# GpSimd works out positions and weights of mixture 2's rows, and mixture 2's first rows are requested one slot sooner

### What does this kernel compute?

```python
def _moe_ref(x, w_gate, w1, w2):
    ...
    expert_idx = np.argmax(logits, axis=1)
    ...
        h = np.maximum(xe @ w1[e], 0.0)
        out[mask] = gate_w[mask, None] * (h @ w2[e])
    ...

def _moe2_ref(x, w_gate, w_noise, noise, w1, w2):
    logits = x @ w_gate
    noise_scale = np.log1p(np.exp(x @ w_noise))
    noisy_logits = logits + noise_scale * noise
    top2 = np.argpartition(-noisy_logits, 2, axis=1)[:, :2]
    top2_l = np.take_along_axis(noisy_logits, top2, axis=1)
    top2_l = top2_l - top2_l.max(-1, keepdims=True)
    top2_w = np.exp(top2_l)
    top2_w /= top2_w.sum(-1, keepdims=True) + 1e-09
    ...
            h = np.maximum(x[mask] @ w1[e], 0.0)
            out[mask] += top2_w[mask, k, None] * (h @ w2[e])
    ...

def reference(**kwargs):
    ...
    x = attn_out.reshape(B * S, D)                 # 14336 rows of 192
    x = _moe_ref(x=x, **moe_kwargs)                # 8 experts, F = 1024
    return _moe2_ref(x=x, **moe2_kwargs)
```

### Which lines change?

VectorE's `place` goes. ScalarE copies the ranks from PSUM into a ring (`take_ranks`); VectorE keeps the reciprocal of the weights' sum (`share_of`) and writes the chosen experts and their one-hot rows into rings of eight as well. GpSimd works out weights and positions in `store_rows`, with nine small operations and a count, `r_placed`, that it waits for between them. VectorE notes at the start of an expert's last slot instead of behind it whether expert 0 has enough rows (`note_late`), with the ranks of the slot before. SyncE requests mixture 2's first rows when one store fewer has landed, and VectorE turns and splits them before it makes the tables. TensorE counts the rows of the experts with two products.

```diff
--- before.py
+++ after.py
@@ -41,7 +41,7 @@
 ROW = META + D
 MAX_SLOTS = [(N * k + E * SLOT) // SLOT for k in (1, 2)]
 PAIRS = F // (2 * P)
-NO_EXPERT = float(1 << 15)
+NO_EXPERT = float(1 << 20)
 RING = 8
 SENT = 32 * SUBS
 EARLY_AT = list(range(4, CHUNKS - 1))
...
         top, top_at = sb("top", [P, SUBS, 8]), sb("top_at", [P, SUBS, 8], mybir.dt.uint32)
-        chosen = sb("chosen", [P, 2, SUBS])
-        hot, both = sb("hot", [P, 2, SUBS, E]), sb("both", [P, SUBS, E], bf16)
-        dm, e2, den = sb("dm", [P, SUBS]), sb("e2", [P, SUBS]), sb("den", [P, SUBS])
+        chosen = sb("chosen", [P, RING, 2, SUBS])
+        hot, both = sb("hot", [P, RING, 2, SUBS, E]), sb("both", [P, SUBS, E], bf16)
+        ranks = sb("ranks", [P, RING, SUBS, E])
+        e2, share = sb("e2", [P, RING, SUBS]), sb("share", [P, RING, SUBS])
+        dm, den = sb("dm", [P, SUBS]), sb("den", [P, SUBS])
         kept = sb("kept", [P, SUBS])
         at = sb("at", [P, 2, SUBS, E])
         posf = sb("posf", [P, 2, SUBS])
+        wt1 = sb("wt1", [P, SUBS, E])
+        at4, at2 = sb("at4", [P, 2, SUBS, 4]), sb("at2", [P, 2, SUBS, 2])
         pos = sb("pos", [P, RING, 2, SUBS], i32)
...
@@ -375,7 +380,7 @@
                 else:
                     sp_.wait_ge(late_ready, PARTS[0])
                     missing = sp_.value_load(late[0:1, 0:1], min_val=0, max_val=1)
-                    sooner = sp_.value_load(one[0][0:1, C_TOTAL + 1:C_TOTAL + 2], min_val=N // SLOT - 1, max_val=MAX_SLOTS[0])
+                    sooner = sp_.value_load(one[0][0:1, C_TOTAL + 1:C_TOTAL + 2], min_val=N // SLOT - 2, max_val=MAX_SLOTS[0])
                     until((scattered2[0], ((sooner + 1) // 2 + missing) * SENT), (scattered2[1], (sooner // 2 + missing) * SENT),
                           (captured[0], first_total + 1), (x_turned[0], first_total + 1))
...
@@ -604,8 +609,14 @@
 
                 def gap_exp(s):
                     act.wait_ge(r_gap_ready, s + 1)
-                    act.wait_ge(r_pos_ready, s)
-                    nc.scalar.activation(e2[:], dm[:], ACT.Exp).then_inc(r_exped, 1)
+                    act.wait_ge(row_free, s)
+                    nc.scalar.activation(e2[:, bass.ds(s % RING, 1), :].rearrange("p o a -> p (o a)"), dm[:], ACT.Exp).then_inc(r_exped, 1)
+
+                def take_ranks(s):
+                    act.wait_ge(r_rank_done, s + 1)
+                    act.wait_ge(row_free, s)
+                    nc.scalar.activation(ranks[:, bass.ds(s % RING, 1)].rearrange("p o a e -> p (o a e)"), bank[7][:, 0:SUBS * E],
...
@@ -638,6 +649,8 @@
                         for p in range(PAIRS - 1):
                             act.wait_ge(l2_done[m], PAIRS * s + p + 1)
                             split_w2_h(PART0[m] + e + 1, p)
+                    if m == 0:
+                        take_ranks(s)
                     weigh_y(s)
                     if last:
...
@@ -855,15 +871,13 @@
                 before_e = t_cum[:, turn, zero:end]
                 link(V.scalar_tensor_tensor(t_word[:, 0:parts], before_e[:, 0:parts], float(WORD), slots, ALU.mult, ALU.add))
                 V.tensor_scalar(one[m][:, 0:parts], t_word[:, 0:parts], -1.0, None, ALU.add)
-                V.tensor_scalar(one[m][:, C_TOTAL + 1:C_TOTAL + 2], before_e[:, parts:parts + 1], -1.0, None, ALU.add)
+                V.tensor_scalar(one[m][:, C_TOTAL + 1:C_TOTAL + 2], before_e[:, parts:parts + 1], -2.0, None, ALU.add)
                 V.tensor_copy(one[m][:, C_TOTAL:C_TOTAL + 1], before_e[:, parts:parts + 1]).then_inc(tables_ready[m], 1)
                 return link
 
             for m in range(2):
                 if m == 0:
                     place_first(CHUNKS - 1, last_chunk)
-                else:
-                    tables(m)
...
@@ -926,49 +940,45 @@
 
                 def mark_two(s, link):
 
-                    link(V.tensor_tensor(chosen[:], top_at[:, :, 0:2].rearrange("p a k -> p k a"),
-                                         bc(kept[:].unsqueeze(1), [P, 2, SUBS]), ALU.add))
-                    link(V.tensor_tensor(hot[:], bc(expert[:].unsqueeze(1).unsqueeze(1), [P, 2, SUBS, E]),
-                                         bc(chosen[:].unsqueeze(3), [P, 2, SUBS, E]), ALU.is_equal))
-                    link(V.tensor_tensor(both[:], hot[:, 0], hot[:, 1], ALU.add))
-                    V.tensor_tensor(count2[:, 1, :], count2[:, 0, :], both[:, 0, :], ALU.add).then_inc(r_mask_ready, 1)
-
-                def place(s, link):
-
-                    dve.wait_ge(r_exped, s + 1)
-                    for a in range(SUBS):
-                        V.scalar_tensor_tensor(wt2[:, a, :], hot[:, 1, a, :], e2[:, a:a + 1], hot[:, 0, a, :], ALU.mult, ALU.add)
-                    link(V.tensor_scalar(den[:], e2[:], 1.0, 1e-9, ALU.add, ALU.add))
-                    dve.wait_ge(r_rank_done, s + 1)
-                    ranks = bank[7][:, 0:SUBS * E].rearrange("p (a e) -> p a e", a=SUBS)
-                    V.tensor_tensor(at[:], bc(ranks.unsqueeze(1), [P, 2, SUBS, E]), hot[:], ALU.mult)
-                    V.reciprocal(den[:], den[:])
+                    dve.wait_ge(r_rank_done, s)
                     link(V.tensor_tensor(count2[:, 0, :], count2[:, 1, :], both[:, 1, :], ALU.add))
                     dve.wait_ge(row_free, s)
                     r = bass.ds(s % RING, 1)
-                    V.reduce_sum(posf[:], at[:], AX.X)
-                    link(V.tensor_tensor(row[:, r, :, WEIGHTS:WEIGHTS + E].rearrange("p o a e -> p (o a) e"), wt2[:],
-                                         bc(den[:].unsqueeze(2), [P, SUBS, E]), ALU.mult))
-                    V.scalar_tensor_tensor(pos[:, r].rearrange("p o k a -> p (o k) a"), chosen[:], float(CAP), posf[:],
-                                           ALU.mult, ALU.add).then_inc(r_pos_ready, 1)
-                    dve.wait_ge(r_pos_ready, s + 1)
+                    now_chosen = chosen[:, r].rearrange("p o k a -> p (o k) a")
+                    now_hot = hot[:, r].rearrange("p o k a e -> p (o k) a e")
+                    link(V.scalar_tensor_tensor(now_chosen, top_at[:, :, 0:2].rearrange("p a k -> p k a"), float(CAP),
+                                                bc(kept[:].unsqueeze(1), [P, 2, SUBS]), ALU.mult, ALU.add))
+                    link(V.tensor_tensor(now_hot, bc(ecap[:].unsqueeze(1).unsqueeze(1), [P, 2, SUBS, E]),
+                                         bc(now_chosen.unsqueeze(3), [P, 2, SUBS, E]), ALU.is_equal))
+                    link(V.tensor_tensor(both[:], now_hot[:, 0], now_hot[:, 1], ALU.add))
+                    V.tensor_tensor(count2[:, 1, :], count2[:, 0, :], both[:, 0, :], ALU.add).then_inc(r_mask_ready, 1)
+
+                def share_of(s, link):
+
+                    dve.wait_ge(r_exped, s + 1)
+                    r = bass.ds(s % RING, 1)
+                    link(V.tensor_scalar(den[:], e2[:, r].rearrange("p o a -> p (o a)"), 1.0, 1e-9, ALU.add, ALU.add))
+                    V.reciprocal(share[:, r].rearrange("p o a -> p (o a)"), den[:]).then_inc(share_ready, 1)
 
                 def route_last(s, link):
                     add_noise(s, link)
                     find_two(s, link)
                     mark_two(s, link)
-                    place(s, link)
-
-                def note_late():
-                    V.tensor_scalar(late[:], bank[7][0:1, 0:1], float(EARLY_ROWS[1] * SLOT), None, ALU.is_lt).then_inc(late_ready, 1)
-
-                STEPS = [10, 0][m]
+                    share_of(s, link)
+
+                def note_late(s):
+                    dve.wait_ge(ranks_out, s)
+                    V.tensor_scalar(late[:], ranks[0:1, bass.ds((s + RING - 1) % RING, 1), 0, 0:1].rearrange("p o e -> p (o e)"), float(EARLY_ROWS[1] * SLOT), None, ALU.is_lt).then_inc(late_ready, 1)
+
+                STEPS = [9, 0][m]
...
                     if first and m == 0:
                         split_gates_l(e, bass.ds(e % E, 1))
+                    if last and m == 0:
+                        note_late(s)
                     for p in range(PAIRS):
                         if first and (m, p) != (0, 0):
...
                     if m == 0:
-                        place(s, link)
-                        if last:
-                            note_late()
+                        share_of(s, link)
...
                     capture(0)
                     dve.wait_ge(captured[m], 1)
-                if m == 0:
-                    tables(m)
+                tables(m)
                 dve.wait_ge(tables_ready[m], 1)
...
@@ -1177,8 +1184,8 @@
 
             for m in range(2):
                 if m == 1:
-                    pe.wait_ge(r_pos_ready, total + 1)
-                    T.matmul(bank[6][:, 0:E], ones_b[:], count2[:, 0, :], start=True, stop=True).then_inc(counted[m], 1)
+                    T.matmul(bank[6][:, 0:E], ones_b[:], count2[:, 1, :], start=True, stop=False)
+                    T.matmul(bank[6][:, 0:E], ones_b[:], both[:, 1, :], start=False, stop=True).then_inc(counted[m], 1)
```

(39 more changed lines are left out.)

### What does the profiler show before the change?

How to read it: one execution, slowest core, us unless ns; L and a number is a source line. 1 busy time by engine, 2 the same in 40 slices (tenths; PEclk the granted TensorE clock), 3 DMA queues, 4 the chain that set the end, 5 groups by cost and what they waited for, 6 DMA issues and landing times.

```text
span 1895.2 us, 50027 instructions
## 1 busy us (share of the span) xinstructions
PE 1821.9 (96%) x13552; PEld 1765.4 (93%) x13552; DVE 1293.0 (68%) x3748; ACT 876.4 (46%) x1948; POOL 855.3 (45%) x1239
## 2 busy tenths in 40 slices
PE   8978999999999999699999999999999999999997
PEld 6648999999999999699999999999999999999997
DVE  5777888888888888755655655655655656656555
ACT  5554555555555555444444443443433434434443
POOL 4888655554444444433333333333333333333333
PEclk9989999999999999899999999999999999999999
DMA  8635544544444343544444444544544544544443
GB/s 289 229 115 149 131 123 118 135 100 120 112 105 118 93 124 86 137 68 50 77 67 50 81 64 51 93 50 51 93 52 51 93 51 54 90 51 74 70 51 40
DMA packets 503377, 178.02 MB, mean 94 GB/s; under 512 B 441383, under 2 KB 484791, under 8 KB 501047
## 3 DMA queue, kind: packets, MB, share of 16 engines
q1 hardware_dynamic: 452135, 118.55, 29.8%
q0 software_dynamic: 51072, 58.70, 17.0%
q10 hardware_dynamic: 144, 0.49, 0.1%
HBM read 102.10 MB, written 78.07 MB: 95 GB/s over the span
## 4 chain that ended last, share of the span: by engine, by line
PE 83%; DVE 6%; issue 5%; DMA 1%; ACT 1%; SPq 1%; DVEq 1%; ACTq 0%; POOL 0%; POOLq 0%
PE bank L1211 27%; PE bank L1212 12%; PE bank L1192 8%; PE bank L1196 8%; PE bank L1195 8%; PE bank L1193 8%; PE bank L1194 7%; PE bank L1063 2%; DVE h_l L905 2%; PE bank L1139 1%; DVE w1hs L705 1%; SPq L355 1%; DMA blocks<-rows_of_mixture 1%; ACT w1hs L465 1%; DVEq L273 0%
## 5 line engine op out<-in xcount | busy, mean ns | idle before, releaser
L1211 PE MATMUL bank<-w2hl,h_h 128*128 128x384 f32 (+1 forms) x2832 | 850.1, 364 | 25.7 <-DVE h_l L905 25.0
L1212 PE MATMUL bank<-w2hl,h_l 128*128 128x192 f32 (+1 forms) x2832 | 721.3, 255 | 0.0
L905 DVE SCALAR_TENSOR_TENSOR h_l<-bank,h_h 128x512 fp32r<-128x512 f32 x708 | 485.7, 687 | 122.4 <-ACT h_h L601 75.9
L601 ACT ACTIVATE h_h<-bank 128x512 fp32r<-128x512 f32 x708 | 423.3, 598 | 307.3 <-PE bank L1196 298.0
L1211 PEld LDWEIGHTS bank<-w2hl,h_h 128*128 128x128 f32 x2832 | 532.9, 188 | 33.9 <-DVE h_l L905 31.3
L1359 POOL DMA_INDIRECT out<-y,at_c x232 | 363.1, 1565 | 404.7 <-DVE y L900 350.6
L1212 PEld LDWEIGHTS bank<-w2hl,h_l 128*128 128x128 f32 x2832 | 542.1, 191 | 0.0
L1192 PE MATMUL bank<-x_hl,w1hs 128*128 128x256 f32 x1416 | 406.2, 287 | 17.2 <-DVE x_hl L875 17.0
L1195 PE MATMUL bank<-x_hl,w1hs 128*128 128x256 f32 x1416 | 401.7, 284 | 0.0
L1196 PE MATMUL bank<-x_hl,w1hs 128*128 128x256 f32 x1416 | 401.5, 284 | 0.0
L1193 PE MATMUL bank<-x_hl,w1ml 128*128 128x256 f32 x1416 | 400.4, 283 | 0.0
(11 more groups left out here) (197 smaller groups left out, 1487.7 us busy)
## 6 DMA issues: line engine op xcount, KB each, us to landing
blocks<-rows_of_mixture SPq DMA_DIRECT2D x716, 64.0 KB
raw<-in_w_of_both SPq DMA_DIRECT2D x18, 1024.0 KB, 5.5
raw<-in_w_of_both SPq DMA_DIRECT2D x18, 768.0 KB
out<-zeros SPq DMA_DIRECT2D x62, 192.0 KB, 9.5
x_in<-in_x SPq DMA_DIRECT2D x15, 768.0 KB, 5.2
raw<-in_moe_w_turned SPq DMA_DIRECT2D x8, 768.0 KB, 5.8
rows_of_mixture<-pad_rows SPq DMA_DIRECT2D x22, 208.0 KB, 2.1
rows_of_mixture<-x_in,pos POOLq DMA_INDIRECT x248
```

The lines of the kernel that those rows point to most:

```text
L601: nc.scalar.activation(h_h[:, 2 * p:2 * p + 2, :].rearrange("p c t -> p (c t)"), bank[1 + p][:], ACT.Relu).then_inc(hh_ready[m], 1)
L905: V.scalar_tensor_tensor(h_l[:, 2 * p:2 * p + 2, :].rearrange("p c t -> p (c t)"), bank[1 + p][:], 0.0, h_h[:, 2 * p:2 * p + 2, :].rearran ...
L1211: T.matmul(dst, h_h[:, c, tok], both, start=(c == 0), stop=False)
L1212: last = T.matmul(bank[5 + a][:, 0:width], h_l[:, c, tok], w2hl[:, c, 0:width], start=False, stop=(c == F // P - 1))
```

### What were the times without the change?

| | |
|---|---|
| median of 3 runs | 1895.25 us (1894.18 to 1896.48) |
| profiled execution, its own time | 1896.91 us |
| span of the profile | 1895.2 us |
| TensorE (PE) busy | 1821.9 us, 96% |
| VectorE (DVE) busy | 1293.0 us, 68% |
| ScalarE (ACT) busy | 876.4 us, 46% |
| GpSimd (POOL) busy | 855.3 us, 45% |
| chain that ended last | PE 83%, DVE 6%, issue 5% |

### What happened to the run time?

The edit cost 7.1% of the run time.

The changed kernel takes 2030.25 us (median of 4 runs, 2028.9 to 2031.03), the kernel before 1895.17. The ratio is 1.0712, with a 95% interval of 1.0693 to 1.073. The profiled execution spans 2028.7 us, the one before 1895.2.

What follows compares the result with a forecast made beforehand. GpSimd's stores were taken to bound the kernel: 62 of 12.8 us from 217 end at 1011, shifting mixture 2's third slot, before at 801.29, by about 210 us, less at most 4 at the join. Forecast 2105 us, between 1955 and 2205.

Steps and rivals of the forecast that it cites:

- TensorE paces mixture 1: Mixture 1's slots: TensorE sets the pace at 9.73 us a slot, so little of the work taken from VectorE is on the path.
- GpSimd's slack of 1.85 us a slot: GpSimd in mixture 1: a store takes 7.88 us of a 9.73 us slot, too little room for nine more operations.
- the chain: GpSimd's nine small operations in each store, with six waits for its own earlier result: 4.9 us with its other waits.
- The way to the other side: Rival: the nine operations hide in GpSimd's idle time, slots stay at 9.73 us, 1891 us in all; chance of faster 0.06.
- The price of a step: GpSimd's chain in each store: one small operation with its wait costs 0.7 to 0.9 us.
- The sum, 62 stores of 12.8 us: GpSimd's stores, started at about 217 us, end at 1011, which shifts mixture 2's third slot by about 210 us.
- the earlier request: Start of mixture 2: requesting its first rows sooner saves at most 4 us at the join.
- the ring lets the slots run only six stores ahead: Ring between slots and GpSimd's stores: slots run only six ahead, and mixture 2's third slot waits until all stores are sent.

### Why was the prediction right in direction, and the size that was off?

The forecast was 2105 us, between 1955 and 2205; the changed kernel took 2030.25 us, the kernel before 1895.17. The main cause is the length of a store on GpSimd. With nine small operations in it a store took 11.36 us in a steady stretch, while a slot of mixture 1 takes TensorE 9.73 us and a store before took 7.88. The ring lets the slots run only six stores ahead, so after the first stores GpSimd set the pace, and mixture 2's third slot, which waits for the last store, was requested at 937.11 us in place of 801.29. That is 135.8 us, and the kernel became 135.1 us slower. Two runs show that it is the store's length. With the pauses left out of the changed kernel (a small memset behind each scatter but the last, which GpSimd waits for) a store fell to 8.48 us and the time to 1915.8 us, while the kernel before gained nothing by the same cut (1896.8 against 1895.4). With the nine operations made twice the last scatter came 161.6 us later and the time grew by 161.5 us.

The steps of the prediction, one by one:

- That TensorE paces mixture 1 and that little of VectorE's saving is on the path: right. VectorE was busy 51.7 us less, and nothing of it showed in the time.
- That GpSimd's slack of 1.85 us a slot would not hold the chain: right, and there was even less. GpSimd begins its stores at 217 us, behind the slots, and in the kernel before the first 24 followed each other every 7.7 to 8.5 us until it had caught up. In the changed kernel it never did: in the steady stretch it waited for nobody but itself, and ScalarE and VectorE waited for the ends of its stores, 113.1 and 55.5 us between 300 and 900 us. The way to the other side, that the operations hide in GpSimd's idle time, opens only when the pauses between the scatters go.
- The price of a step, estimated at 0.7 to 0.9 us from the 1.01 us of idle between a memset and the scatter behind it: too high. From one operation to the next that waits for it the trace after shows 0.33 to 0.37 us (508.01 to 508.36 to 508.69). Only the last step, from the positions to the first scatter, has a gap of that size, 0.85 us. The chain took 3.17 us in place of 4.9; made twice, its second time took 2.45 us, without that last gap.
- The sum, 62 stores of 12.8 us: too high by 1.2 us a store. The first operations of the first and of the last store start at 217.6 and 923.7, so 61 stores took 706.1 us, 11.58 each. The difference, 62 x 1.22 = 76 us, is what lies between the 2105 us that were forecast and the 2030 measured. That it is no larger is in part luck, since two errors stand against each other. While the other engines stood, a store with the chain took 10.84 us, 1.96 less than forecast, which is 121 us in all; and the stores were 0.74 us longer than that on average, 46 us that the sum left out. Of these, 11.5 us are six stands of 1.7 to 2.2 us where GpSimd's loop of eight stores begins a new turn.
- That the earlier request would save up to 4 us at the join, where mixture 2 begins: wrong in sign. The kernel before with nothing but the new order at the join took 1898.3 us, ratio 1.0015 [1.0006, 1.0024]. Counted from the last transpose of mixture 1, the first rows were requested 4.8 us sooner, but the tables now stand behind the transpose of these rows, and the pad rows and the second slot's rows, which wait for the tables, went out 0.2 and 0.4 us later.
- That the ring lets the slots run only six stores ahead, and that the end of all stores sets the time: right. A ring of 14 let the slots run further ahead and moved the idle time to the join (one wait of 93.3 us in place of 51.4); the time fell by 16 us only, to 2014.0.

The prediction did not see one cost, which the long stores hide. VectorE's `mark_two`, the step that marks the chosen experts, grew from 0.74 to 1.32 us, and where the expert changes VectorE is on the path. Without the pauses 20.7 us stayed above the kernel before; with one small count put back where it had been, 10.5 of them went. In the kernel as changed this should cost nothing, since GpSimd sets the pace; no run shows that by itself.

The Trainium skill, "GPSIMD Engine Reference", section 4.1 (Engine selection), advises VectorE for elementwise work and puts GpSimd at about twice its time for two inputs. These traces agree with that more than the durations say: the 128x32 product has a duration of 0.27 us on GpSimd and of 0.19 on VectorE, which reads the ranks from PSUM, but the next operation, which does not need the product, starts 0.21 us behind it on GpSimd (506.56 to 506.77) and 0.11 us behind it on VectorE in the kernel before (767.12 to 767.23). Section 2.1 of that page (Instruction dispatch) says that consecutive GpSimd instructions are no barrier between its cores, and that one which reads partitions that another core wrote in the instruction before must wait on that one's semaphore. The nine operations each stay within their partitions; whether their six waits are needed, no run here shows. Of a step of 0.33 to 0.37 us the operation itself is 0.19 to 0.22 us, hardly more with 16 elements in a partition than with 4; the rest is the wait and the start.

### What carries over to other kernels?

Before work is moved to an engine that is half idle, add up its own cycle, with every wait between dependent steps, and hold that against the cycle of the stage: here 45% busy meant a slack of 1.85 us in 9.73, and 3.2 us went in. If it doesn't fit, look for what the cycle can do without: without its pauses the same store, chain and all, took 8.48 us. Where a stage ends with "all sent", a longer cycle is paid once for every turn, and a deeper ring moves most of the wait to the end. When the new bottleneck is lifted, look again: what it hid (here 20 us, on VectorE and by a smaller part at the join) appears.

### What was not expected of the hardware?

On GpSimd a wait between two small operations cost little (0.33 to 0.37 us from start to start), but a scatter that waits for GpSimd's own operation started 0.85 to 1.01 us behind that operation's end, and 0.30 us behind the scatter before it when there was nothing to wait for. The wait alone does not explain it: the scatters of mixture 1's rows, earlier in the same trace, also wait for a pause, for a count that is a constant and not a register's value, and started 0.30 us behind its end (a pause from 197.32 to 197.54, the scatter at 197.84). Which of the differences between the two loops makes up the rest was not tested.

At each new turn of its loop of eight stores GpSimd stood 1.7 to 2.2 us in the changed kernel, and 0.39 us at the first such turn in the kernel before (in front of 281.47); the traces don't show why. While the other engines stood still two stores followed each other in 10.84 us (890.56 to 901.40), in the steady stretch in 11.36; the trace shows single scatters of 1.5 us there in place of 1.04, and doesn't show why.
